# A Pool subtraction of 1024 columns cut into eight of 128, in the last block of a mixture-of-experts kernel

## The edit

Block 5's eight chunks are subtracted on Pool in eight instructions of 128 columns each instead of one of 1024. Only the last of the eight raises the counter that others wait for. Blocks 0 to 4 keep their instructions.

```diff
+PARTS = 8
+PART = 2 * DM // PARTS
@@
                 pool.wait_ge(w_hi_done, n - FIRST + 1)
                 low_part(f, slice(0, 2 * DM)).then_inc(w_lo_done, 1)
 
+            def low_weights_in_parts(f, n):
+                pool.wait_ge(w_hi_done, n - FIRST + 1)
+                for part in range(PARTS):
+                    last = low_part(f, slice(part * PART, (part + 1) * PART))
+                last.then_inc(w_lo_done, 1)
+
@@
             next_input(NTOK - 1)
             for f in range(FC):
-                low_weights(f, (E + 1) * FC + f)
+                low_weights_in_parts(f, (E + 1) * FC + f)
```

## The program it belongs to

```python
# attention, batch 2, heads 8, sequence 576, head size 64, window 64
attn = softmax(mask(scale * q @ k.T));  x = (attn @ v) as (1152, 512)

# four experts, d_model 512, d_ff 1024
p = domain_probs / (domain_probs.sum(-1, keepdims=True) + 1e-9)
for e in range(4):
    h = np.maximum(x @ w1[e], 0.0)
    out += p[:, e:e + 1] * (h @ w2[e])

# second layer, d_ff 2048
h = out @ w_in
g = h * np.cos(h)
return g @ w_out
```

## Where the time went without the edit

| | |
|---|---|
| time, median of 3 | 681.76 us (681.07 to 683.96) |
| profiled execution, its own time | 683.99 us, span 682.2 us |
| TensorE matmul busy | 649.3 us (95%) x3960 |
| vector engine (DVE) busy | 319.0 us (47%) x718 |
| ScalarE (ACT) busy | 237.7 us (35%) x511 |
| Pool busy | 156.2 us (23%) x100 |
| chain that ended last, by engine | PE 90%, DVE 3%, ACT 3%, POOL 3% |

### Its profile

The page is one execution under the profiler, slowest core; times in us unless marked ns, Lnnn a source line. Parts: engine busy times, 40 slices in busy tenths (PEclk is TensorE's granted clock), DMA queues, the critical chain, the costliest instruction groups (busy, mean ns, idle before and its releaser), DMA issues.

```text
span 682.2 us, 10822 instructions
## 1 busy us (share of the span) xinstructions
PE 649.3 (95%) x3960; PEld 617.4 (91%) x3960; DVE 319.0 (47%) x718; ACT 237.7 (35%) x511; POOL 156.2 (23%) x100
## 2 busy tenths in 40 slices
PE   5867789999999999999999999999999999899998
PEld 4757679999999999999999999999899999799996
DVE  4542264232423232423232423234866688866664
ACT  5752352113211113311123211126455466544453
POOL 6632210005500015400015303055600025300000
PEclk9987899999999999999999999999999999899999
DMA  9961130003400003300004200003200003001011
GB/s 286 302 222 49 62 135 1 1 1 104 144 0 1 0 0 124 123 0 0 0 10 138 99 1 0 0 32 123 93 2 0 1 32 92 1 1 47 0 46 47
DMA packets 21684, 39.59 MB, mean 58 GB/s; under 512 B 2064, under 2 KB 13328, under 8 KB 21648
## 3 DMA queue, kind: packets, MB, share of 16 engines
q1 hardware_dynamic: 21564, 39.08, 17.6%
q10 hardware_dynamic: 84, 0.02, 0.0%
HBM read 36.72 MB, written 2.38 MB: 57 GB/s over the span
## 4 chain that ended last, share of the span: by engine, by line
PE 90%; DVE 3%; ACT 3%; POOL 3%; issue 2%; POOLq 0%; ACTq 0%; DVEq 0%
PE bank L721 43%; PE bank L749 29%; PE bank L752 14%; POOL w_lo L314 2%; PE bank L713 2%; PE bank L700 1%; ACT w_hi L418 1%; ACT arena L394 1%; DVE hp_lo L550 0%; PE bank L685 0%; POOL mask L291 0%; DVE arena L583 0%; DVE arena L588 0%; DVE arena L525 0%; DVE arena L577 0%
## 5 line engine op out<-in xcount | busy, mean ns | idle before, releaser
L721 PE MATMUL bank<-x_hi,w_hi 128*128 128x384 f32 (+1 forms) x576 | 197.7, 343 | 11.6 <-POOL w_lo L314 11.3
L721 PE MATMUL bank<-x_hi,w_lo 128*128 128x384 f32 (+1 forms) x576 | 195.3, 339 | 0.0
L721 PE MATMUL bank<-x_lo,w_hi 128*128 128x384 f32 (+1 forms) x576 | 195.1, 339 | 0.0
L314 POOL TENSOR_TENSOR w_lo<-w_raw,w_hi 128x1024 fp32r<-128x1024 f32 (+1 forms) x52 | 117.4, 2261 | 331.0 <-ACT w_hi L418 325.3
L423 ACT ACTIVATE hp_hi<-h_raw 128x384 fp32r<-128x384 f32 x144 | 75.0, 523 | 304.3 <-DVE h_raw L556 282.8
L556 DVE SCALAR_TENSOR_TENSOR h_raw<-bank,p_bc 128x384 f32<-128x384 f32 x96 | 53.3, 557 | 179.7 <-PE bank L721 178.7
L749 PE MATMUL bank<-hp_hi,w_hi 128*128 128x384 f32 x384 | 130.8, 341 | 1.8 <-DVE hp_lo L550 1.8
L749 PE MATMUL bank<-hp_lo,w_hi 128*128 128x384 f32 x384 | 128.9, 336 | 0.0
L749 PE MATMUL bank<-hp_hi,w_lo 128*128 128x384 f32 x384 | 128.8, 335 | 0.0
L721 PEld LDWEIGHTS bank<-x_hi,w_hi 128*128 128x128 f32 x576 | 109.9, 191 | 15.8 <-POOL w_lo L314 12.3
L550 DVE TENSOR_TENSOR hp_lo<-h_raw,hp_hi 128x384 fp32r<-128x384 f32 x144 | 91.1, 635 | 69.6 <-ACT hp_hi L423 69.6
(11 more groups left out here) (46 smaller groups left out, 468.4 us busy)
## 6 DMA issues: line engine op xcount, KB each, us to landing
w_raw<-in_weights SPq DMA_DIRECT2D x44, 512.0 KB, 3.5
arena<-in_q SPq DMA_DIRECT2D x12, 192.0 KB, 4.8
p_bc<-p_scratch SPq DMA_DIRECT2D x4, 576.0 KB, 6.7
result<-arena SPq DMA_DIRECT2D x9, 256.0 KB, 2.1
w_raw<-in_weights SPq DMA_DIRECT2D x8, 256.0 KB, 5.6
arena<-in_k SPq DMA_DIRECT2D x8, 224.0 KB, 4.6
arena<-in_v SPq DMA_DIRECT2D x4, 384.0 KB, 3.6
arena<-in_v SPq DMA_DIRECT2D x4, 320.0 KB, 6.6
```

The costliest lines, as they stand in the source:

```text
L314: return nc.gpsimd.tensor_tensor(w_lo[:, f, cols], w_raw[:, f % STAGE, cols], w_hi[:, f, cols], ALU.subtract)
L721: last = nc.tensor.matmul(ps[:, 0:TOK], w[:, f, chunk(c)], x[:, c, token_cols(t)], start=c == 0 and i == 0, stop=c == DC - 1 and i == 2)
```

## Measured

New time over old: 0.9939, so faster.

| | before | after |
|---|---|---|
| time, median | 682.77 us (681.07 to 683.96, 6 runs) | 678.74 us (676.85 to 679.73, 6 runs) |
| profiled execution, span | 682.2 us | 675.0 us |
| from the first subtraction of block 5 to the end of the span | 682.2 - 555.1 = 127.1 us | 675.0 - 552.6 = 122.4 us |

The ratio is 0.9939 with a 95% interval of 0.9916 to 0.9962: faster by 0.61%, or 4.2 us (the two medians differ by 4.0).

A forecast was written before the change was run, and what follows sets the result against it. TensorE was taken to bound the kernel where the change acts. The prize of 2.8 + (3.87 - 2.08) = 4.6 us, minus about 0.4, gave a 4.2 us gain from 681.8: 677.6 us, range 676.3 to 681.6.

The forecast's parts named there:

- The prize: Before the last block: TensorE's 2.8 us wait plus nine matmuls taking 3.87 us instead of 2.08, 4.6 us in all.
- That the vector engine gets in between two Pool instructions: L550 ended amid two gapless Pool instructions, so the vector engine gets its turn; eight places to get in instead of one.
- Pool's cost: Block 5's subtractions on Pool: 128 columns take 0.47 us, a chunk 3.8 us, 1.4 us more; none should reach TensorE.
- five chunks of time: Pool has about 4.2 us a chunk, and the weights are wanted five chunks later.
- What was left to lose: Before the last block: 0.6 to 1 us of lateness left against some 4, a stall of 0 to 0.7 us.
- three meetings in the cell before the last block: Vector instructions meeting Pool there three times, each held 0.2 us on average, 0.45 at most, instead of up to 2.
- The number: Whole kernel: gain of 4.6 minus about 0.4, or 4.2 us, from 681.8 to 677.6 us.
- The strongest way to the other side: Vector engine loses its turn or meets Pool in every instruction; time ends at 682 to 685 us; slower given 0.06.
- The other half of it: Vector engine meets Pool in every instruction for the longer 3.8 us per chunk; lateness stays near 4 us or grows 2 to 3.

## Afterwards

### Why the prediction was right

**Cause of the gain.** Before the change the vector engine came 2.8 us late with the copy of the first output bank, since several of its instructions had waited for Pool's subtraction of 1024 columns to end. TensorE stood still for that time and then, at a granted clock of 0.66 over five microseconds, ran nine matmuls in 3.87 us instead of 2.08. With eight instructions of 128 columns both are gone: from the first subtraction of block 5 to the end the kernel takes 122.4 us instead of 127.1. The whole kernel takes 678.7 us instead of 682.8, 0.61% less.

**The prize was sized rightly.** It had been put at 2.8 + 1.8 = 4.6 us, from the wait and the slow matmuls behind it. The stretch became 4.7 us shorter, and with seven eighths of Pool's work left out it took the same 122.4 us, so nothing was left over.

**That the vector engine gets in between two Pool instructions** was read from two of 1024 columns without a gap, between which a held instruction came through. With eight parts it does so each time: the split of the hidden chunk takes 0.82 us where a single Pool instruction made it 2.76.

**Pool's cost was sized rightly, and lies off the path.** 3.8 us a chunk had been forecast from the durations at 512 and 1024 columns, and 3.89 was measured, in cells of 4.19 us. That it came so close is in part luck: the instructions start 0.42 us apart, which makes 3.4 us a chunk, and about 0.5 us more is Pool's own waiting, since two of the eight take 0.78 and 0.62 us where the others take 0.46. The prediction had no such term. It also gave the weights five chunks of time, where TensorE wants them three cells after their subtraction starts (12.7 us); with 3.89 us a chunk that changed nothing. Where the slack really ends was shown with 32 parts: 7.8 us a chunk, TensorE waits for the weights, and the kernel takes 700.1 us.

**What was left to lose was put too high.** A lateness of 0.6 to 1 us was forecast, from three meetings in the cell before the last block with holds of 0.2 us on average, and a stall of 0 to 0.7. In the cells before the last block only the split of the hidden chunk is held, by 0.27 us, and there is no stall. The cosine's two other vector instructions that Pool can hold take 0.36 and 0.56 us there, as without Pool, although Pool works nearly straight through. They start when Pool's instruction of 128 columns has only 0.10 and 0.12 us left, and would be held only by what is left plus 0.22 or 0.42 us, less than they take anyway. So the forecast hold of 0.2 us on average came to nothing for these two by the moment at which they start. With four parts of 256 columns the same two are held, for up to 0.5 and 0.6 us.

**The number came out at the forecast distance from its start.** A gain of 4.2 us had been taken from 681.8; measured are 4.2 us by the ratio, from a kernel before that stood at 682.8 over six runs. That the two agree to the tenth is luck: the interval of the ratio allows 2.6 to 5.7 us, and where the change acts 4.7 us were gained.

**What the prediction had not seen** is that the loss is one of falling out of step, and not a sum of holds. Pool starts each chunk when ScalarE's copy of it is done, and that is 0.05 us before the split of the hidden chunk. Held 2.2 us by a single instruction, the split delays the rest of the cell; the next chunk's Pool instruction then falls on the next cosine's vector instructions. Several runs show this. With the order of two unequal instructions alone exchanged the stretch is 122.5 us (128 columns first) or 124.0 us (896 first). With single instructions of 1024 columns that only start 0.8 us later, after the split, TensorE waits 0.4 us instead of 2.8, and the kernel takes 678.4 us. Two parts give 122.9 us. Six chunks in parts and two whole give 122.5 us without a wait, although the two whole ones were those that lay on the last cosine; and with only those two in parts it is 123.1. So eight parts are more than it takes, and adding up the holds of the cell before the last block, as the prediction did, gives a wrong stall for other splits: the same way of reckoning gave 0.8 to 2 us for two whole chunks on that cosine, and there was none.

**The strongest way to the other side** had been that the vector engine loses its turn to closely following Pool instructions. With 256 of them without a gap the split takes 0.61 us at most. The other half of it, more meetings in the longer time on Pool, did not come either: with eight parts Pool works 3.89 of every 4.19 us, and TensorE does not wait.

### What to carry to other kernels

Look for vector instructions on the critical path that take longer in one place than in another: if they end 0.42 us after a Pool instruction that was under way when they started (0.22 for the one with a single operand), Pool holds them, and a short Pool instruction at the point of meeting, or a later start of the long one, takes the loss away without taking work from Pool. Count first what the parts cost on Pool (here about 0.17 us each beside 2.1 ns a column, an estimate from the durations at 1024, 512 and 128 columns: 2.36, 1.28 and 0.46 us) against the time that a chunk has. A long subtraction that feeds two users can also be cut where the first one's share ends and be given a counter of its own; with this in block 0 and parts in blocks 4 and 5 the kernel took 668.05 us against 682.39 before.

### What the runs showed of the hardware

**Where a held vector instruction ends.** The split of the hidden chunk was seen behind Pool instructions of six lengths. In the cases below it started 0.05 to 0.06 us after one of them.

| Pool instruction, columns | 1024 | 896 | 512 | 256 | 128 | 32 |
|---|---|---|---|---|---|---|
| its duration, us | 2.39 | 2.12 | 1.29 | 0.74 | 0.46 | 0.26 |
| the split's duration, us | 2.76 | 2.48 | 1.65 | 1.10 | 0.82 | 0.61 |

In every column the split ends 0.41 to 0.42 us after the Pool instruction; by itself it takes 0.55. Of the split, at 557 to 585 us with eight parts, and of the same instruction with thirty-two parts (min/median/max ns, each from its own trace):

```profile
L560 DVE TENSOR_TENSOR hp_lo<-h_raw,hp_hi x7: 817/819/822, 556.8 to 582.3; 128x384 fp32r<-128x384 f32 x7
```

```profile
L560 DVE TENSOR_TENSOR hp_lo<-h_raw,hp_hi x6: 605/609/612, 554.5 to 575.6; 128x384 fp32r<-128x384 f32 x6
```

And of Pool's subtraction with eight parts, 577 to 582 us:

```profile
L318 POOL TENSOR_TENSOR w_lo<-w_raw,w_hi x11: 456/463/802, 576.9 to 581.9; 128x128 fp32r<-128x128 f32 x11
```

The longest of these, 0.80 us, was under way while the split ran: Pool waits as well.

**Why two instructions of the cosine were not held with eight parts.** The first and the third of its vector instructions, with the Pool instruction that was under way (from the timelines of the kernel after, 576.30 to 576.31 and 577.30 to 577.31 us):

```profile
575.91 0.46 POOL L318 TENSOR_TENSOR w_lo<-w_raw,w_hi 128x128 fp32r<-128x128 f32 x1
576.27 0.36 DVE L593 TENSOR_SCALAR arena<-arena 128x384 f32<-128x384 f32 x1 [0.85 <-ACT arena L438]
```

```profile
576.91 0.47 POOL L318 TENSOR_TENSOR w_lo<-w_raw,w_hi 128x128 fp32r<-128x128 f32 x1
577.26 0.56 DVE L598 SCALAR_TENSOR_TENSOR arena<-arena 128x384 f32<-128x384 f32 x1
```

Pool's instructions have 0.10 and 0.12 us left. The end of Pool's plus 0.22 us (for L593) or 0.42 us (for L598) lies just before the end that each reaches by itself. With four parts, at 562.08 us, L598 met a Pool instruction with 0.70 us left and took 1.12 us, which is 0.70 + 0.42. The exceptions are first instructions of the cosine that met the last 0.13 us of a Pool instruction and took longer than this gives: with eight parts one took 0.69 us behind the start of the last block, and with thirty-two parts one took 0.54 us at 573.97. Probably the next Pool instruction held them; no run tries it by itself.

**What a pause of TensorE costs after it.** A pause of its matmuls of 2.8 us was followed by nine matmuls in 3.87 us, at a granted clock of 0.66 over the five microseconds around them (the lower of its two levels, 1.2 GHz, for two thirds of that time, and 2.4 GHz for the rest). Pauses of 0.14 us (two parts), 0.39 (two split chunks), 0.44 (single instructions after the split), 0.60 (four parts) and 1.20 us (896 columns first) were followed by nine in 2.32 to 2.36 us at full clock. In this place a short wait cost 0.3 us beside itself, and the long one 1.8 us.
